# A long real-part transform and a gated feed-forward layer on one core: the factorization of the length changed from 47 x 64 with twiddles to a prime-factor map with folds

## The chip, the core and the metric

One core of a Trainium2 chip runs the whole kernel in one launch. The metric is the device time of the launch in microseconds. TensorE is the matrix engine (PE in the profile), VectorE is DVE, ScalarE is ACT, GpSimd is POOL, and SyncE (SP) issues all DMAs of this kernel.

## The reference

```
X = fft(x, axis=1); X = fft(X, axis=2); a = X.real      # x: 4 x 3008 x 256
h = a.reshape(12032, 256) @ w_in                        # w_in: 256 x 2048
g = h * sigmoid(h)
out = g @ w_out                                         # w_out: 2048 x 256
```

The real part of the two-dimensional transform is even under the reversal of both indices, so only half of the positions along the sequence is computed, together with the sum and the difference that give the mirrored half.

## The kernel before

**The transform along the sequence** has length 3008 = 47 x 64. The first stage (dft47) is a matmul over n1 (47, padded to 48). Two halves of n2 lie beside each other on the partitions, so it works on 96 rows and is block diagonal (ROWS1 = 96). A batch comes in 8 chunks of 4 values of n2 each; before the matmul, positions d and 256 - d are folded by an addition and a subtraction (fold_chunk, L312 to L318). The result goes through a DRAM scratch (a_scr) to change which index lies on the partitions. The second stage (dft64, L382 to L393) takes 24 values of k1, 8 a tile, in two parities, as one float32 matmul of 128 rows and 64 columns for each value and parity, with the twiddle factors in a table (twiddle, 1.5 MB). Its results uv are the operands of the first layer, whose weights have been multiplied by the transform along the 256 positions at the start (transform_weights, L439 to L448). The one column that the fold leaves out (position 128) is computed apart at the start for all batches (L472 to L480 and dft64_mid) and added by DVE from u_mid and e_mid.

**Precision.** The large products are made of three fp32r matmuls, high x high, low x high and high x low (split_product, L395 to L398; in layer2 L427, L429 and L433). ACT rounds the high part, DVE or POOL subtracts it for the low part. The first stage of batch 0 (dft47_first, L370 to L380) is a plain float32 matmul; that of batches 1 to 3 (dft47_chunk, L359 to L368) is a split product, six fp32r matmuls a chunk, with ACT's round_x (L572) and DVE's rest_x (L681) ahead of it. The second stage and the weights' transform are plain float32. The trace shows each float32 matmul as two records, and each fp32r matmul as one.

**The order.** A batch has 48 units: 3 tiles of 482, 512 and 512 positions times 16 slices of the hidden width. Unit r is layer1 (6 matmuls into one of two halves of the PSUM ring), then DVE's make_h (L652 to L658), ACT's silu twice (g and its rounded form, L542 and L544), POOL's split_g (L327), and layer2 (12 matmuls into acc), which TensorE does LAG = 3 units later. A list written by hand (schedule) says after which unit the other jobs stand on TensorE, ACT and DVE: the second stage of the next tile after units 4, 5, 20, 21, 38 and 39, and the first stage's chunks of the next batch after units 8, 11, 14, 17, 23, 26, 29 and 32. POOL folds each chunk five units ahead. Each job takes the next half of the ring, waits until ACT or DVE has freed it (freed) and tells by filled that it is full. SP's queue is in order: in batch() (L279) loads of x, load_a, store_a, store_out and load_mid follow each other, each with its wait.

**The start** is a sequence of its own. SP loads x and the tables, DVE folds, TensorE does the first stage, ACT copies to a_first, SP stores and loads a_scr (L200, L215). Meanwhile the weights are transformed and split. The middle column's weights go by way of DRAM: mid_row to w_mid (L262) to e_mid (L266), then um to mid_rows (L225) to u_mid (L220).

Of the kernel before, what the change touches and what calls it, by code (L numbers as in the profile page):

```python
# [29 lines left out]
N1P = 48  # L30
# [3 lines left out]
GROUPS = 8  # L34
TILES = K1 // GROUPS
WIDTH = [ZERO_COLS + (GROUPS - 1) * N2] + [GROUPS * N2] * (TILES - 1)
# [4 lines left out]
CHUNK = 4  # L41
CHUNKS = HALF // CHUNK
ROWS1 = 2 * N1P
# [5 lines left out]
DFT47_AFTER = [8, 11, 14, 17, 23, 26, 29, 32]  # L49
FOLD_AFTER = {r - 5: c for c, r in enumerate(DFT47_AFTER)}  # L50
ROUND_AFTER = {r - 3: c for c, r in enumerate(DFT47_AFTER)}
REST_AFTER = {r - 2: c for c, r in enumerate(DFT47_AFTER)}
# [22 lines left out]

AM_SLOT, UM_FIRST_SLOT, UV_SLOT, UM_SLOT = CHUNKS, CHUNKS + 1, CHUNKS + 2, CHUNKS + 4
FIRST_SLOT = CHUNKS + 5
assert len(JOBS) % 2 == 0 and CHUNKS % 4 == 0 and UNITS % 2 == 0 and UNITS % LAG == 0


def build(nc, x, x_mid, w_in, w_out, dft47_t, twiddle_t, fold_t, out):
# [6 lines left out]
    a_scr = nc.dram_tensor("a_scr", (BATCH, 2, 2 * K1, HALF, DIM), f32, kind="Internal").ap()  # L88

    with ExitStack() as ctx:  # L90
# [6 lines left out]

        dft47 = sb("dft47", [ROWS1, ROWS1])
        dft47_hi, dft47_lo = sb("dft47_hi", [ROWS1, ROWS1], f32r), sb("dft47_lo", [ROWS1, ROWS1], f32r)
        twiddle = sb("twiddle", [P, K1, 2, N2])  # L100
# [4 lines left out]
        um = sb("um", [BATCH, COLS])  # L105

        with ExitStack() as raw:
            xin = sb("xin", [ROWS1, 4, CHUNK, 2, P], stack=raw)
            xf = sb("xf", [ROWS1, 2, CHUNK, 2, P], stack=raw)
        x_hi = sb("x_hi", [ROWS1, 4, CHUNK, 2, P], f32r)  # L110
        x_lo = sb("x_lo", [ROWS1, 2, CHUNK, 2, P], f32r)
        a_out = sb("a_out", [ROWS1, 2, CHUNK * DIM])
        a_in = sb("a_in", [P, GROUPS, 2, P])

# [11 lines left out]
        fold = sb("fold", [P, 2, 2, P])  # L126
        with ExitStack() as early:
            a_first = sb("a_first", [ROWS1, CHUNKS - 2, CHUNK * DIM], stack=early)
            xm = sb("xm", [N1P, BATCH, N2], stack=early)
            am = sb("am", [P, BATCH, K1], stack=early)  # L130
# [15 lines left out]
        twiddle_loaded = [sem(f"twiddle_loaded{i}") for i in range(2)]  # L146
        win_loaded, dft47_loaded = sem("win_loaded"), sem("dft47_loaded")
        wout_loaded = [sem(f"wout_loaded{i}") for i in range(2)]
        xm_loaded = sem("xm_loaded")
        x_loaded = [sem(f"x_loaded{i}") for i in range(4)]  # L150
        folded = sem("folded")
        dft47_hi_ready, dft47_lo_ready = sem("dft47_hi_ready"), sem("dft47_lo_ready")
        x_hi_ready, x_lo_ready = sem("x_hi_ready"), sem("x_lo_ready")
# [37 lines left out]
        def _(sp):  # L191
            def load_x(b, c):
                sp.dma_start(xin[:, c % 4], x[b, c]).then_inc(x_loaded[c % 4], 16)

            def store_a(b, c, slot, first=False):
                dst = a_scr[b].rearrange("h q (c i) d -> c (h q) (i d)", c=CHUNKS)[c]
                half, _, read, _ = slot
                sp.wait_ge(freed[half], read)
                src = a_first[:, c] if first and c < CHUNKS - 2 else a_out[:, c % 2]
                sp.dma_start(dst, src).then_inc(a_stored[c % 2], 16)  # L200

            def load_a(b, j, before=None):

                src = a_scr[b].rearrange("h (c j k) i d -> c h j i k d", c=2, k=GROUPS)
                stored = (b + 1) * (16 * CHUNKS // 2)
# [4 lines left out]
                for i in range(2 if j == 0 else 0):  # L210
                    sp.wait_ge(a_stored[i], stored)
                for c in range(2):
                    for half in range(2):
                        row = c * N2 + half * HALF
                        sp.dma_start(a_in[row:row + HALF].rearrange("p k s d -> p k (s d)"),  # L215
                                     src[c, half, j]).then_inc(a_loaded, 16)
# [24 lines left out]

            load_x(0, 0)
            sp.dma_start(dft47[:, :], dft47_t).then_inc(dft47_loaded, 16)
            for c in range(1, 4):
                load_x(0, c)
            for c in range(4, 6):
                sp.wait_ge(folded, c - 3)
                load_x(0, c)
            sp.dma_start(fold[:, :, :, :], fold_t).then_inc(fold_loaded, 16)
            sp.dma_start(win[:, 0, :], w_in[0:P, :]).then_inc(win_loaded, 16)  # L250
            for c in range(6, CHUNKS):
                sp.wait_ge(folded, c - 3)
                load_x(0, c)
            sp.dma_start(win[:, 1, :], w_in[P:2 * P, :]).then_inc(win_loaded, 16)
            sp.dma_start(xm[:, :, :], x_mid).then_inc(xm_loaded, 16)
            for c in range(CHUNKS):
                store_a(0, c, ring_slot(c), first=True)
            sp.dma_start(twiddle[:, 0:GROUPS], twiddle_t[:, 0:GROUPS]).then_inc(twiddle_loaded[0], 16)
# [5 lines left out]
            sp.dma_start(twiddle[:, GROUPS:K1], twiddle_t[:, GROUPS:K1]).then_inc(twiddle_loaded[1], 16)  # L264
# [14 lines left out]
            def batch(b, jobs, last):  # L279
                if not last:  # L280

                    sp.wait_ge(filled, b * len(JOBS) + FIRST_SLOT + LAG)
                    for c in range(4):
                        load_x(b + 1, c)
                load_a(b, 2, job_slot(jobs, ("odd", 1), b))
                if not last:
                    for c in range(4):
                        sp.wait_ge(filled, job_slot(jobs, ("dft47", c), b)[3])
                        load_x(b + 1, c + 4)
                        store_a(b + 1, c, job_slot(jobs, ("dft47", c), b))  # L290
                store_out(b, 0)
                if not last:
                    load_mid(b + 1, 0)
                    for c in range(4, CHUNKS):
                        store_a(b + 1, c, job_slot(jobs, ("dft47", c), b))
# [16 lines left out]
        def fold_chunk(eng, ops, b, c, before=None):  # L312
            eng.wait_ge(x_loaded[c % 4], (b * (CHUNKS // 4) + c // 4) * 16 + 16)
            if before:
                eng.wait_ge(filled, before[3])
            lo, hi = xin[:, c % 4, :, 0, :], xin[:, c % 4, :, 1, :]
            ops.tensor_tensor(xf[:, c % 2, :, 0, :], lo, hi, ALU.add)
            ops.tensor_tensor(xf[:, c % 2, :, 1, :], lo, hi, ALU.subtract).then_inc(folded, 1)  # L318

        @block.gpsimd  # L320
        def _(pool):
# [9 lines left out]

            pool.wait_ge(eo_lo_ready, 4)
# [8 lines left out]
            def batch(b, jobs):  # L341
                for at, (kind, arg) in enumerate(jobs):
                    if kind == "unit":
                        split_g(b, arg)
                        c = FOLD_AFTER.get(arg)
                        if c is not None and jobs is JOBS:
# [11 lines left out]
        def _(pe):  # L358
# [80 lines left out]
            def transform_weights(parity, banks):  # L439


                for q in banks:
                    if parity == 0:
                        pe.wait_ge(eo_lo_ready, q + 1)
# [341 lines left out]
```

## Time and profile before

| | |
|---|---|
| runs | 907.92, 908.79, 912.19 us; median 908.79 |
| profiled execution | span 907.4 us from the first to the last instruction, on its one core; no other time is listed for it |
| TensorE | busy 892.7 us (98%), weight loads 735.0 |
| DVE, ACT, POOL | 462.5, 473.8 and 516.8 us (51%, 52%, 57%) |
| DMA | 60.12 MB, 66 GB/s over the span |
| mean granted clock | 0.994 |

A share of busy time counts an engine's instructions whether or not they matter for the end; the chain that ended last follows the work back from the end. Matmuls overlap in the records, so the time that one takes in the stream is read from start to start.

### The profile page before, as it was taken

The page shows a single profiled execution, that of the slowest core. Times are in us where ns is not written, and L with a number is a line of the kernel's source. Part 1 is how long each engine was busy: PE and PEld are TensorE (multiplying, and loading weights), DVE is VectorE, ACT ScalarE, POOL GpSimd, SP SyncE. Part 2 cuts the span into 40 slices and gives each one's busy share as a digit, 9 for nine tenths or more (in the row PEclk, how much of TensorE's full clock was granted, in tenths as well). Part 3 has the DMA queues.
Part 4 walks back from the last instruction along what each step waited for, and adds up shares of the span by engine and source line. Part 5 has one row for each costly group of instructions (what it writes and reads, how often), then busy time and mean ns, then how long its engine had stood idle before and what let it go on. Part 6 is the DMA issues. An engine that isn't in the chain of part 4 may idle for free.

```text
span 907.4 us, 11782 instructions
## 1 busy us (share of the span) xinstructions
PE 892.7 (98%) x4112; PEld 735.0 (81%) x4112; DVE 462.5 (51%) x677; ACT 473.8 (52%) x512; POOL 516.8 (57%) x246
## 2 busy tenths in 40 slices
PE   7899999999999999999999999999999999999998
PEld 2578888888888888888888888888888888888886
DVE  4275554545444555555545555454544544544543
ACT  4365555555454655555454555555544445454553
POOL 0138756656456766765555775665646555555554
PEclk9889999999999999999999999999999999999999
DMA  9883140113206122014203423011420310100101
GB/s 277 256 213 72 46 124 1 36 49 91 47 1 165 46 70 90 18 35 122 47 1 88 100 58 118 7 36 35 105 47 0 84 22 1 44 1 1 47 1 47
DMA packets 33981, 60.12 MB, mean 66 GB/s; under 512 B 5065, under 2 KB 22013, under 8 KB 33537
## 3 DMA queue, kind: packets, MB, share of 16 engines
q1 hardware_dynamic: 33922, 59.34, 23.9%
q8 instruction: 37, 0.61, 0.3%
q14 instruction: 22, 0.18, 0.1%
HBM read 34.37 MB, written 24.95 MB: 65 GB/s over the span
## 4 chain that ended last, share of the span: by engine, by line
PE 95%; DMA 3%; DVE 1%; issue 0%; ACT 0%; SPq 0%; DVEq 0%
PE acc L433 19%; PE acc L427 19%; PE acc L429 19%; PE ring L396 11%; PE ring L397 11%; PE ring L398 11%; PE ring L391 5%; DMA xin<-x_dev 1%; PE ring L376 1%; DMA a_scr<-a_out 1%; DMA a_in<-a_scr 1%; PE ring L459 0%; DVE wo_lo L637 0%; DVE base L652 0%; DVE xf L318 0%
## 5 line engine op out<-in xcount | busy, mean ns | idle before, releaser
L327 POOL TENSOR_TENSOR g_lo<-g,g_hi 128x1024 fp32r<-128x1024 f32 (+1 forms) x192 | 453.8, 2364 | 351.4 <-ACT g_hi L544 351.4
L542 ACT ACTIVATE g<-h 128x1024 f32<-128x1024 f32 (+1 forms) x192 | 200.5, 1044 | 381.0 <-DVE h L657 380.8
L652 DVE SCALAR_TENSOR_TENSOR base<-u_mid,e_mid,ring 128x512 f32<-128x512 f32 (+1 forms) x192 | 141.4, 736 | 320.3 <-PE ring L398 310.9
L433 PE MATMUL acc<-g_lo,wo_hi 128*128 128x512 f32 (+1 forms) x768 | 297.5, 387 | 0.0
L429 PE MATMUL acc<-g_hi,wo_lo 128*128 128x512 f32 (+1 forms) x768 | 297.1, 387 | 0.0
L427 PE MATMUL acc<-g_hi,wo_hi 128*128 128x512 f32 (+1 forms) x768 | 297.0, 387 | 0.0
L544 ACT ACTIVATE g_hi<-h 128x1024 fp32r<-128x1024 f32 (+1 forms) x192 | 197.1, 1026 | 0.0
L433 PEld LDWEIGHTS acc<-g_lo,wo_hi 128*128 128x128 f32 x768 | 144.7, 188 | 28.2
L429 PEld LDWEIGHTS acc<-g_hi,wo_lo 128*128 128x128 f32 x768 | 144.3, 188 | 28.2
L427 PEld LDWEIGHTS acc<-g_hi,wo_hi 128*128 128x128 f32 x768 | 144.3, 188 | 27.9
L656 DVE TENSOR_TENSOR h<-base,ring 128x512 f32<-128x512 f32 (+1 forms) x192 | 130.0, 677 | 19.3
L657 DVE TENSOR_TENSOR h<-base,ring 128x512 f32<-128x512 f32 (+1 forms) x192 | 128.6, 670 | 0.0
L396 PE MATMUL ring<-uv_hi,e_hi 128*128 128x512 f32 (+1 forms) x192 | 77.6, 404 | 0.1
L397 PE MATMUL ring<-uv_hi,e_lo 128*128 128x512 f32 (+1 forms) x192 | 74.6, 388 | 0.0
L397 PE MATMUL ring<-uv_hi,o_lo 128*128 128x512 f32 (+1 forms) x192 | 74.4, 388 | 0.0
L398 PE MATMUL ring<-uv_lo,e_hi 128*128 128x512 f32 (+1 forms) x192 | 74.4, 388 | 0.0
L396 PE MATMUL ring<-uv_hi,o_hi 128*128 128x512 f32 (+1 forms) x192 | 74.4, 388 | 0.0
L398 PE MATMUL ring<-uv_lo,o_hi 128*128 128x512 f32 (+1 forms) x192 | 74.0, 385 | 0.0
L391 PEld LDWEIGHTS ring<-twiddle,a_in 128*128 128x128 f32 x384 | 48.6, 200 | 7.1 <-DMA a_in<-a_scr 4.8
L637 DVE TENSOR_TENSOR uv_lo<-ring,uv_hi 128x512 fp32r<-128x512 f32 (+1 forms) x24 | 16.3, 681 | 71.7 <-ACT uv_hi L533 71.7
L391 PE MATMUL ring<-twiddle,a_in 128*128 128x64 f32 (+1 forms) x384 | 48.0, 281 | 4.3 <-DMA a_in<-a_scr 3.9
L396 PEld LDWEIGHTS ring<-uv_hi,e_hi 128*128 128x128 f32 x192 | 36.2, 189 | 8.2 <-issue 0.7
(50 smaller groups left out, 547.4 us busy)
## 6 DMA issues: line engine op xcount, KB each, us to landing
xin<-x_dev SPq DMA_DIRECT2D x32, 384.0 KB, 5.8
a_in<-a_scr SPq DMA_DIRECT2D x48, 256.0 KB, 4.9
a_scr<-a_out SPq DMA_DIRECT2D x26, 384.0 KB, 3.5
out_t<-out_sb SPq DMA_DIRECT2D x32, 256.0 KB, 3.9
out_t<-out_sb SPq DMA_DIRECT2D x16, 241.0 KB, 2.8
a_scr<-a_first SPq DMA_DIRECT2D x6, 384.0 KB, 9.4
win<-w_in SPq DMA_DIRECT2D x2, 1024.0 KB, 8.4
wout<-w_out SPq DMA_DIRECT2D x2, 1024.0 KB, 7.4
```

The costliest lines, as they stand in the source:

```text
L327: nc.gpsimd.tensor_tensor(g_lo[r % LAG][:, :, 0:WIDTH[j]], g[:, r % 2, :, 0:WIDTH[j]], g_hi[r % LAG][:, :, 0:WIDTH[j]].bitcast(f32), ALU.s ...
L391: last = nc.tensor.matmul(ring[:, half, 0, at:at + n], a_in[:, q, parity, :], twiddle[:, k1, parity, 0:n], start=True, stop=True)
L396: nc.tensor.matmul(dst, w_hi, v_hi, start=start, stop=False)
L397: nc.tensor.matmul(dst, w_lo, v_hi, start=False, stop=False)
L398: return nc.tensor.matmul(dst, w_hi, v_lo, start=False, stop=stop)
L427: nc.tensor.matmul(acc[:, a, 0:WIDTH[j]], wo_hi[:, f, w], g_hi[r % LAG][:, s, 0:WIDTH[j]], start=f == 0, stop=False)
L429: nc.tensor.matmul(acc[:, a, 0:WIDTH[j]], wo_lo[:, f, w], g_hi[r % LAG][:, s, 0:WIDTH[j]], start=False, stop=False)
L433: last = nc.tensor.matmul(acc[:, a, 0:WIDTH[j]], wo_hi[:, f, w], g_lo[r % LAG][:, s, 0:WIDTH[j]], start=False, stop=f == FB - 1)
L542: nc.scalar.activation(g[:, r % 2, :, 0:WIDTH[j]], h[:, r % 2, :, 0:WIDTH[j]], ACT.Silu)
L544: nc.scalar.activation(g_hi[r % LAG][:, :, 0:WIDTH[j]], h[:, r % 2, :, 0:WIDTH[j]], ACT.Silu).then_inc(g_hi_ready, 1)
L652: nc.vector.scalar_tensor_tensor(base[:, r % 2, w], u_mid[j][:, :], e_mid[:, f:f + 1], ring[:, half, 0, w], ALU.mult, ALU.add).then_inc(ba ...
L656: nc.vector.tensor_tensor(h[:, r % 2, 0, w], base[:, r % 2, w], ring[:, half, 1, w], ALU.add)
```

## The change

- The twiddle factors go. Position n of the sequence is 64 n1 + 47 n2 modulo 3008 (points), so that the transform is a product of one of length 47 and one of length 64. The host lays x out accordingly, four signed copies (plus or minus n1, plus or minus n2) of each position and both orders of d.
- Three folds by additions take the place of one: over d (sum_x), over the sign of n2 (even_odd_x) and over n1 (corner_x). For batch 0 DVE does the first two and TensorE does the third by accumulation, 8 matmuls of 128 columns a slot (dft47_first). For the later batches POOL does all three, in the three units from 4 + 3c on for slot c.
- n1 has 24 rows after the fold, times 4 groups of n2: 96 rows, and 24 more (120) where n2 = 32 is carried, in the slots 0 to 3. a_scr has half the size.
- The first stage of batches 1 to 3 is float32 with no split: four parts (two halves of the slots, two kinds), two matmuls of 512 columns each, after the units 18, 19, 30 and 31. round_x and rest_x go.
- The second stage pairs two values of k1 in one matmul of 128 columns (98 for the first pair), 4 instead of 8 for each tile and parity, with one table dft64 (128 KB) for all.
- w_in is loaded in four parts, store and load of the scratch are cut anew, and x is loaded behind a wait for the sum four slots before (xs_ready).

The core of the diff:

```diff
-DFT47_AFTER = [8, 11, 14, 17, 23, 26, 29, 32]
-FOLD_AFTER = {r - 5: c for c, r in enumerate(DFT47_AFTER)}
+GROUPS, SLOTS = 4, 8
+ROWS1 = K1 * GROUPS
+ROWS0 = ROWS1 + K1
+XBUF = 4
+SUM_AFTER = {4 + 3 * c: c for c in range(SLOTS)}
+EVEN_ODD_AFTER = {r + 1: c for r, c in SUM_AFTER.items()}
+CORNER_AFTER = {r + 2: c for r, c in SUM_AFTER.items()}
+DFT47_AFTER = [18, 19, 30, 31]
...
             def load_x(b, c):
-                sp.dma_start(xin[:, c % 4], x[b, c]).then_inc(x_loaded[c % 4], 16)
+                if not isinstance(b, int) or b or c >= XBUF:
+                    sp.wait_ge(xs_ready, b * SLOTS + c - XBUF + 1)
+                n = ROWS0 if c == 0 else ROWS1
+                sp.dma_start(xin[0:n, c % XBUF], x[b, c, 0:n]).then_inc(x_loaded[c % XBUF], 16)
...
+            def load_win(q):
+                w = slice(q * 512, q * 512 + 512)
+                src = w_in.rearrange("(k p) f -> p k f", p=P)
+                sp.dma_start(win[:, :, w], src[:, :, w]).then_inc(win_loaded[q], 16)
...
             load_x(0, 0)
+            sp.dma_start(dft47[:, :, :], dft47_t).then_inc(dft47_loaded, 16)
+            for c in range(1, SLOTS):
                 load_x(0, c)
             sp.dma_start(fold[:, :, :, :], fold_t).then_inc(fold_loaded, 16)
+            sp.dma_start(xm[:, :, :, :], x_mid).then_inc(xm_loaded, 16)
+            sp.dma_start(mid47[:, :, :, :], mid47_t).then_inc(mid47_loaded, 16)
+            load_win(0)
+            store_a_first(0)
+            sp.dma_start(dft64[:, :, :], dft64_t).then_inc(dft64_loaded, 16)
+            load_win(1)
+            store_a_first(2)
+            load_win(2)
+            store_a_first(4)
+            load_win(3)
+            store_a_first(6)
             load_a(0, 0)
...
+        def sum_x(eng, ops, b, c):
+            n = rows(c)
+            eng.wait_ge(x_loaded[c % XBUF], (b * (SLOTS // XBUF) + c // XBUF) * 16 + 16)
+            ops.tensor_tensor(xs[0:n, c % 2], xin[0:n, c % XBUF, :, 0, :], xin[0:n, c % XBUF, :, 1, :],
+                              ALU.add).then_inc(xs_ready, 1)
+        def even_odd_x(eng, ops, b, c):
+            n = rows(c)
+            eng.wait_ge(xs_ready, b * SLOTS + c + 1)
+            ops.tensor_tensor(xeo[0:n, c % 2, 0], xs[0:n, c % 2, 0:2], xs[0:n, c % 2, 2:4], ALU.add)
+            ops.tensor_tensor(xeo[0:n, c % 2, 1], xs[0:n, c % 2, 0:2], xs[0:n, c % 2, 2:4],
+                              ALU.subtract).then_inc(xeo_ready, 1)
...
+            def corner_x(b, c):
+                n = rows(c)
+                pool.wait_ge(xeo_ready, b * SLOTS + c + 1)
+                lo, hi = xeo[0:n, c % 2, :, 0, :], xeo[0:n, c % 2, :, 1, :]
+                dst = xc[c // (SLOTS // 2)][0:n, :, c % (SLOTS // 2), :]
+                nc.gpsimd.tensor_tensor(dst[:, 0:2], lo, hi, ALU.add)
+                nc.gpsimd.tensor_tensor(dst[:, 2:4], lo, hi, ALU.subtract).then_inc(xc_ready, 1)
...
+            def dft47_part(b, q, half, used):
+                part, kind = q // 2, q % 2
+                n = rows(part * SLOTS // 2)
                 pe.wait_ge(freed[half], used)
+                pe.wait_ge(xc_ready, (b - 1) * SLOTS + part * (SLOTS // 2) + SLOTS // 2)
+                for s in range(2):
+                    at = kind * 2 + s
+                    last = nc.tensor.matmul(ring[0:ROWS1, half, s, :], dft47[0:n, at],
+                                            xc[part][0:n, at].rearrange("p i d -> p (i d)"),
+                                            start=True, stop=True)
                 last.then_inc(filled, 1)
...
             def dft47_first(c, half, used):
+                n = rows(c)
+                pe.wait_ge(xeo_ready, c + 1)
                 if used is not None:
                     pe.wait_ge(freed[half], used)
+                for kind in range(2):
+                    for s in range(2):
+                        at = kind * 2 + s
+                        dst = ring[0:ROWS1, half, 0, at * P:at * P + P]
+                        nc.tensor.matmul(dst, dft47[0:n, at], xeo[0:n, c % 2, s, 0], start=True, stop=False)
+                        last = nc.tensor.matmul(dst, dft47[0:n, at + 2 * kind], xeo[0:n, c % 2, s, 1],
+                                                start=False, stop=True)
                 last.then_inc(filled, 1)
...
+            def dft64_tile(j, parity, half, used, tile):
                 if parity == 0:
                     pe.wait_ge(a_loaded, tile * 64 + 64)
                 pe.wait_ge(freed[half], used)
-                for q in range(GROUPS):
-                    k1 = GROUPS * (j % TILES) + q
-                    n = ZERO_COLS if k1 == 0 else N2
-                    at = q * N2 - (N2 - ZERO_COLS if j % TILES == 0 and q else 0)
-                    last = nc.tensor.matmul(ring[:, half, 0, at:at + n], a_in[:, q, parity, :],
-                                            twiddle[:, k1, parity, 0:n], start=True, stop=True)
+                for i in range(PAIRS):
+                    at, n = pair_columns(j % TILES, i)
+                    last = nc.tensor.matmul(ring[:, half, 0, at:at + n], a_in[:, i, parity, :],
+                                            dft64[:, parity, P - n:P], start=True, stop=True)
                 last.then_inc(filled, 1)
...
-            for c in range(CHUNKS):
-                fold_chunk(dve, nc.vector, 0, c, ring_slot(c - 2) if c >= 2 else None)
+            for c in range(SLOTS):
+                if c == 1:
+                    dve.wait_ge(x_zeroed, 1)
+                sum_x(dve, nc.vector, 0, c)
+                if c >= 2:
+                    dve.wait_ge(filled, ring_slot(c - 2)[3])
+                even_odd_x(dve, nc.vector, 0, c)
```

## Rows read from the trace of the kernel before

**Rows 1.** The page: busy time, and by slices of 22.7 us the clock and GB/s.

```profile
PE 892.7 (98%) x4112; PEld 735.0 (81%) x4112; DVE 462.5 (51%) x677; ACT 473.8 (52%) x512; POOL 516.8 (57%) x246
...
PEclk9889999999999999999999999999999999999999
...
GB/s 277 256 213 72 46 124 1 36 49 91 47 1 165 46 70 90 18 35 122 47 1 88 100 58 118 7 36 35 105 47 0 84 22 1 44 1 1 47 1 47
```

**Rows 2.** The page: the chain that ended last, shares of the span by line.

```profile
PE acc L433 19%; PE acc L427 19%; PE acc L429 19%; PE ring L396 11%; PE ring L397 11%; PE ring L398 11%; PE ring L391 5%; DMA xin<-x_dev 1%; PE ring L376 1%; DMA a_scr<-a_out 1%; DMA a_in<-a_scr 1%; PE ring L459 0%; DVE wo_lo L637 0%; DVE base L652 0%; DVE xf L318 0%
```

**Rows 3.** Timeline of TensorE: start us, us, engine, line, operation, tiles, shape.

```profile
85.79 0.39 PE L396 MATMUL ring<-x_hi,dft_hi 96*96 96x512 f32 x1
...
87.17 0.39 PE L396 MATMUL ring<-uv_hi,e_hi 128*128 128x482 f32 x1
...
91.13 0.38 PE L396 MATMUL ring<-uv_hi,e_hi 128*128 128x482 f32 x1
...
95.09 0.38 PE L396 MATMUL ring<-uv_hi,e_hi 128*128 128x482 f32 x1
```

**Rows 4.** The chain in order of time: start us, us, what, number of records.

```profile
139.37 1.73 PE ring L391 x16
...
145.29 1.73 PE ring L391 x16
...
169.39 0.24 PE ring L398
183.03 0.24 PE ring L398
...
222.09 1.73 PE ring L391 x16
```

**Rows 5.** Timeline of TensorE: the middle column's second stage, 4 weight columns.

```profile
32.64 1.01 PE L459 MATMUL ring<-twiddle,am 128*4 128x34 f32 x16 [0.24 <-DMA twiddle<-twiddle_t]
```

**Rows 6.** Timeline of the weight loads: two successive loads at L446.

```profile
25.02 0.19 PEld L446 LDWEIGHTS acc<-win,fold 128*128 128x128 f32 x1 [0.24 <-issue]
25.45 0.19 PEld L446 LDWEIGHTS acc<-win,fold 128*128 128x128 f32 x1 [0.24 <-issue]
```

**Rows 7.** Groups by line and form: count, busy us, mean ns, idle before, releaser.

```profile
L327 POOL TENSOR_TENSOR g_lo<-g,g_hi 128x1024 fp32r<-128x1024 f32 x128 | 307.7, 2404 | 231.7 <-ACT g_hi L544 231.7
...
L327 POOL TENSOR_TENSOR g_lo<-g,g_hi 128x964 fp32r<-128x964 f32 x64 | 146.0, 2284 | 119.8 <-ACT g_hi L544 119.8
...
L317 POOL TENSOR_TENSOR xf<-xin 96x512 f32<-96x512 f32 x24 | 31.0, 1293 | 0.0
```

**Rows 8.** The chain in order of time, in the start.

```profile
10.68 7.29 DMA xin<-x_dev
...
19.34 3.71 PE ring L376 x8
...
24.12 7.25 DMA a_scr<-a_out
...
32.82 6.64 DMA a_in<-a_scr
39.51 6.19 PE ring L391 x32
...
49.21 0.70 PE ring L396
```

**Rows 9.** Timeline of the start: the middle column's DMAs, DVE's first base, unit 3.

```profile
33.31 0.35 SPq L262 DMA_DIRECT2D w_mid<-mid_row  x1
...
39.28 0.39 SPq L266 DMA_DIRECT2D e_mid<-w_mid  x1
...
42.81 0.34 SPq L220 DMA_DIRECT2D u_mid<-mid_rows  x1
...
51.56 0.72 DVE L652 SCALAR_TENSOR_TENSOR base<-u_mid,e_mid,ring 128x482 f32<-128x482 f32 x1 [4.56 <-PE ring L398]
...
57.60 0.48 PE L396 MATMUL ring<-uv_hi,e_hi 128*128 128x482 f32 x1
```

More of the change, by code:

```diff
@@ L368, in dft47_chunk @@
                 last.then_inc(filled, 1)
             def dft47_first(c, half, used):
-                pe.wait_ge(folded, c + 1)
+                n = rows(c)
+                pe.wait_ge(xeo_ready, c + 1)
                 if used is not None:
                     pe.wait_ge(freed[half], used)
-                for q in range(2):
-                    last = nc.tensor.matmul(
-                        ring[0:ROWS1, half, q, :], dft47[:, :],
-                        xf[:, c % 2, 2 * q:2 * q + 2].rearrange("p i s d -> p (i s d)"),
-                        start=True, stop=True)
@@ L380, in dft47_first @@
-                last.then_inc(filled, 1)
-            def dft64(j, parity, half, used, tile):
+                for kind in range(2):
+                    for s in range(2):
[4 more added lines that the diff above has]
+                                                start=False, stop=True)
@@ L442, in transform_weights @@
                 for q in banks:
+                    pe.wait_ge(win_loaded[q], 16)
                     if parity == 0:
@@ L448, in transform_weights, with dft47_mid @@
                     last.then_inc(eo_done, 1)
+            def dft47_mid(slot):
+                half, used, _, _ = ring_slot(slot)
+                pe.wait_ge(freed[half], used)
+                pe.wait_ge(mid47_loaded, 16)
+                pe.wait_ge(xm_folded, 1)
+                for h1 in range(2):
+                    for kind in range(2):
+                        row = h1 * N2 + kind * HALF
+                        for b in range(BATCH):
+                            w = slice(b * K1 // 2, (b + 1) * K1 // 2)
+                            last = nc.tensor.matmul(ring[row:row + HALF, half, 0, w], xm_eo[:, kind, b, :],
+                                                    mid47[:, kind, h1, :], start=True, stop=True)
+                last.then_inc(filled, 1)
             def dft64_mid(slot, tiles):
@@ L750, in tables @@
     return [np.ascontiguousarray(t, np.float32) for t in
-            (dft47.reshape(ROWS1, ROWS1), twiddle.reshape(P, K1, 2, N2), fold)]
+            (dft47.reshape(ROWS0, 6, ROWS1), mid47.reshape(2 * K1 * 2, 2, 2, K1 // 2),
+             dft64.reshape(P, 2, P), fold)]
+FIRST_K2 = (np.arange(N2) + ZERO_COLS) % N2
 def kernel(x, moe_w_in, moe_w_out):
```

312 lines of the change are left out of this document (153 added, 159 removed).

## The prediction

> **What bounds the kernel now.** I read the page first: TensorE is busy for 98% of the span, and its granted clock is full except in two slices near the start [rows 1]. The chain that ended last is TensorE's by the same page: its largest lines are the products of the second layer (L427, L429, L433), the first layer and first stage (L396 to L398), and the second stage (L391) with 5% [rows 2]. So in the steady part only TensorE's own time counts, and every microsecond taken from its stream comes off the total. Before about 57.6 us, where unit 3 starts, the order of DMAs and of DVE counts as well.
>
> The timeline of TensorE then gives prices from start to start, since its matmuls overlap in the records. A unit of 18 matmuls 482 wide takes 95.09 - 91.13 = 3.96 us, and one chunk of the first stage (six fp32r matmuls) takes 87.17 - 85.79 = 1.38 us [rows 3]. In the chain, the ends of two first-stage chunks three units apart are 183.03 - 169.39 = 13.64 us apart, so a unit at 512 columns is (13.64 - 1.38) / 3 = 4.09 us; from one L391 piece to the next are 145.29 - 139.37 = 5.92 us, a unit and one piece of the second stage (a tile's one parity), which is thus 5.92 - 4.09 = 1.83 us [rows 4]. The check is the sum: 64 units x 3.96 + 128 x 4.09 - 3 first layers already done (4.0) + 24 chunks x 1.38 (33.1) + 22 second-stage pieces x 1.83 (40.3) = 846.3 us, and the loop runs from 57.6 to about 904. There is no stall in it to win; only work can be removed.
>
> **Second stage (dft64).** Before, one piece is 8 float32 matmuls of 64 columns, which the trace shows as 16 records in 1.73 us, 0.108 us each [rows 4]; the other 0.10 of the 1.83 us is the change of type there and back, or a little of each record. What limits a record? The piece of tile 0 has two of its 16 records 34 columns wide instead of 64 and takes the same 1.73 us [rows 4]; the same matmul with 4 weight columns instead of 128 takes 1.01 us for 16 records, drain included [rows 5]. So it is the load of 128 float32 weight columns, about 0.11 us, and not the streaming. Wide float32 records hide that load wholly: at L446 (128x128 weights, 512 columns) loads start 25.45 - 25.02 = 0.43 us apart [rows 6]; 0.43 us for 512 columns is 0.84 ns a column. A record of 128 columns thus streams for 0.107 us, as long as its load. The change makes 4 matmuls of 128 columns of the 8, so 8 records; I take the larger of 0.108 and 0.107 for each. Bounds: 0.107 from streaming alone, 0.108 + 0.107 = 0.215 if nothing overlaps. The lower value is taken because the wide records show the load hidden. A piece becomes 8 x 0.108 = 0.86 us and between 0.05 and 0.10 for the type, if the 0.10 falls by half with the records or not at all; at 0.94 it saves 0.89, and 22 pieces in the loop save 19.6 us.
>
> The Trainium skill, "TensorE: Matmul & The Clock Gate", Part 3 (What overlaps and what doesn't), says that a weight load runs beside a matmul in flight only if their row groups differ. Here they never differ, and the spacing at L446 speaks against it; by that rule the pieces would save nothing.
>
> **First stage in the loop (dft47).** Per batch 8 chunks of six fp32r matmuls go, 24 x 1.38 = 33.1 us. In come four parts of two float32 matmuls 512 wide, 4 records x 0.43 = 1.72 us a part [rows 6]; that the rows don't matter is seen at L376, where 96 rows take 3.71 / 8 = 0.46 us a record with the drain [rows 8]. The change of type costs what it costs around the second stage, at most 0.10 us, and I take 0.05. 12 parts x 1.77 = 21.2 us, a saving of 11.9 us. The weights' split at the start goes too.
>
> **The other engines in the loop.** ACT loses the rounding of x and half of its copies, DVE loses the rest of x; both had idle time, so that is worth nothing on the path. What covers the longer fold is POOL's slack. Before, a chunk costs POOL two operations at 1.29 us in one unit. After, a slot costs one 512-element operation (1.29) and four of 256, spread over three units. From 1024 elements at 2.40 us and 512 at 1.29 [rows 7] a 256-element one comes to 1.29 - 256 x 2.17 ns = 0.74 us; bounds 0.65 (half) and 1.29 (as the larger). A unit with two of these costs POOL 2.40 + 1.48 = 3.88 us, where TensorE takes 4.09; at 482 columns 2.28 + 1.48 = 3.76 against 3.96. It fits, narrowly, and the product of g's remainder is read three units later. I cost it at nothing; without that cover it is the second rival. The parts wait for a fold that ended two or three units before (slot 3 after unit 15, part 0 after unit 18), so this new wait should be no idle time. On the sync queue each load of x now waits for a sum that is four slots old, and load_a of the next tile stands behind it; the loads are issued by unit 13, the next tile is wanted at unit 20, and a store or load there lands in a few us. The stores of a and loads of a move half the bytes; they are hidden now and stay hidden.
>
> **The start.** The chain of before: the last x chunks land at 10.68 + 7.29 = 18.0, the last store of a is issued at 24.12 and takes 7.25, the last load of a takes 6.64 to 39.5, then come the second stage and the middle column, and unit 0 starts at 49.2 [rows 8]. After its wait for a_in TensorE goes at its lower clock (the second and third slices of the page [rows 1]): the 32 records of L391 take 6.19 us there [rows 8], not 2 x 1.73.
>
> After: x is 3.2 MB as before and must come 96 to 276 KB later, since the tables of the first stage grew. A slot is 16 records of 128 columns, 16 x 0.107 = 1.7 us, against 3.71 us for two chunks before: equal, and so is DVE's work a slot (1024 elements a partition), so the first stage ends near 22.3 us; before, it ended at 19.34 + 3.71 = 23.05, held up by the late x. Up to the last store of a the queues must move 7.7 MB (x 3.2, w_in 2.1, a 1.6, tables and the rest 0.8) where it was 9.2 MB in 29.4 us; at the page's 256 to 313 KB a us (the second slice of [rows 1]; 9.2 MB in 29.4 us) that store lands between 27 and 32, I take 29. a_in is half as large; four issues and the landing put it at 33.5. TensorE itself arrives there at 22.3 + 6 banks x 1.72 + 1.0 (middle column's first stage) + 0.9 (its second) and some 0.4 of hand-overs = 34.9. So the wait for a_in goes, and with it the low clock. The second stage takes 1.9, the copies of uv and the rest of the middle column 1.8, unit 0 starts at 38.6.
>
> What is late next is the vector for the middle column: w_mid is issued at 33.31, its successor e_mid only at 39.28, the load of u_mid at 42.81, and DVE's first base waits for TensorE until 51.56 [rows 9]. After, w_mid goes out behind load_a, near 31. Its store had 2.5 MB of a_in and twiddle beside it and now has 0.5 MB; I take 3 of the 6 us. u_mid is then issued at 37.5 and, with the 4.8 us left over, lands at 42.3; the bound with the old 9.5 us for the chain is 45. From there DVE's sequence (base, h, e_lo, wo_lo) is as long as before: 57.6 less 51.56. So the start gives back 51.56 - 42.3 = 9.3 us; bounds 6.5 and, if TensorE is the limit, 11.7.
>
> **Sum.** 19.6 + 11.9 + 9.3 = 40.8 us. From the span of 907.4 that leaves 866.6; the median of the runs is 1.4 above the span, so 868.0 us, and the half of an execution outside the span does not change.
>
> **Rivals.** First, weight loads are not hidden behind short streams. A record of the second stage then takes 0.215 us, a piece 1.8 as before, and the 19.6 us are not won; in the start 64 small matmuls (128 records) pay some 0.08 each, 10 us. Result 898. For it: nothing shows a 128-column float32 stream. Against: 34 columns cost what 64 do. The skill's rule gives this outcome. Chance 0.05.
>
> Second, POOL falls behind. In units 4 to 27 TensorE needs 12 x 3.96 + 12 x 4.09 + 4 x 0.94 + 2 x 1.77 = 103.9 us and POOL's splits 12 x 2.28 + 12 x 2.40 = 56.2, which leaves 47.7 for eight folds, 6.0 each; mine is 1.29 + 4 x 0.74 = 4.3. At the upper bound of five times 1.29 it is 6.45, 4 us too much a batch, 12 in all: 880. Chance 0.06.
>
> Third, on the other side: the same place, but with folds so slow that POOL sets the pace outright. The gain of 40.8 us is gone when POOL adds 13.6 us a batch: (47.7 + 13.6) / 8 = 7.7 us a fold, nearly twice mine, and a little more for the lead that three g buffers give. For it: the operands are strided and cross-buffered; against: the 512-element fold was strided too and took 1.29 with DVE busy. At 9 us a fold it adds 3 x 24.3 = 73 us: 941. Chance 0.02.
>
> Fourth, the start gives nothing, because u_mid or w_in is late by as much as was won: 877. Chance 0.07.
>
> **How the numbers follow.** The forecast has 0.80. Its own spread is the start (2.4 us better to 3 worse) and a few tenths a segment for changes of type (34 segments, 3 us). The range goes from 861 to 881, so it takes in the fourth rival and POOL at its bound. A difference of about 0.5% is what a measurement of this kernel tells from none. Faster by more: 0.96 (all but the third and an unnamed stall); same 0.02; slower 0.02.
>
> **What would show it.** L391 pieces of 8 records in about 0.9 us; 12 parts of 4 records 0.43 apart; unit 0 starting near 38.6 with the clock full from 10 us on; DVE's first base near 42; POOL busy some 555 us and no wait of TensorE for g_lo or xc. It is wrong if L391's pieces stay near 1.8, if TensorE idles between units 4 and 30, or if the first base still starts after 46.

## The result, and the profile after

The changed kernel takes 882.58 us (median of 4 runs, 881.75 to 883.22) against 908.36 us before, a ratio of 0.972 with an interval of 0.9695 to 0.9745. The profiled execution took 882.52 us, its span is 880.7 us. Forecast were 868.0 us with a range of 861 to 881: the sign is right, and 14.6 us are missing.

The page of the changed kernel, busy time, clock and the chain by line (L483, L485 and L489 are the second layer now, L452 to L454 the first, L447 the second stage of the transform, L414 its first):

```profile
PE 868.3 (99%) x3912; PEld 705.4 (80%) x3912; DVE 435.5 (49%) x660; ACT 435.4 (49%) x474; POOL 558.9 (63%) x321
...
PEclk9999999999999999999999999999999999999999
...
PE acc L483 20%; PE acc L489 20%; PE acc L485 20%; PE ring L452 10%; PE ring L453 10%; PE ring L454 10%; PE ring L414 2%; PE ring L447 2%; PE acc L503 1%; PE ring L429 1%; PE ring L430 1%; DMA xin<-x_dev 0%; PE ring L529 0%; DVE wo_lo L691 0%; DVE base L706 0%
```

TensorE is still nearly always busy, and the two slices at the lower clock [rows 1] are gone. So the missing time is no wait. The second layer, which the change doesn't touch, has a larger share than in [rows 2], but the span is shorter; shares alone don't show whether its matmuls changed.

The chain in order of time, to hold against [rows 4]:

```profile
35.94 0.91 PE ring L447 x8
...
115.38 1.72 PE ring L414 x4
121.30 1.72 PE ring L414 x4
...
127.21 0.89 PE ring L447 x8
...
132.29 0.89 PE ring L447 x8
```

Eight records of 128 columns take 0.89 us, four of 512 take 1.72: both pieces are what was forecast. But from 115.38 to 121.30 are 5.92 us, and less the 1.72 that is a unit of 4.20 us, not 4.09. The timeline of TensorE says the same of a unit that has no piece beside it, and shows that the units of 482 columns have kept their 3.95:

```profile
87.29 0.39 PE L452 MATMUL ring<-uv_hi,e_hi 128*128 128x482 f32 x1
...
91.24 0.39 PE L452 MATMUL ring<-uv_hi,e_hi 128*128 128x482 f32 x1
...
141.42 0.40 PE L452 MATMUL ring<-uv_hi,e_hi 128*128 128x512 f32 x1
...
145.62 0.40 PE L452 MATMUL ring<-uv_hi,e_hi 128*128 128x512 f32 x1
```

In 145.62 - 141.42 = 4.20 us go 18 matmuls, 0.233 us each, where [rows 4] gives 4.09 / 18 = 0.227. It is so in most units: of those of 512 columns that the trace has with all their 18 matmuls, 82 of 101 take 4.20 us, and in the kernel before 82 of 98 take 4.07 to 4.09. There are 128 units of 512 columns: 128 x 0.11 = 14.1 us. That is nearly all of the missing time, and it lies in instructions whose code, shapes and number are the same in both kernels.

The start, from the timelines of SP, DVE and TensorE, against [rows 9]:

```profile
31.03 0.24 SPq L289 DMA_DIRECT2D w_mid<-mid_row  x1
32.41 0.38 SPq L292 DMA_DIRECT2D e_mid<-w_mid  x1
...
36.06 0.36 SPq L243 DMA_DIRECT2D u_mid<-mid_rows  x1
```

```profile
41.96 0.72 DVE L706 SCALAR_TENSOR_TENSOR base<-u_mid,e_mid,ring 128x482 f32<-128x482 f32 x1 [2.94 <-DMA u_mid<-mid_rows]
```

```profile
47.78 0.49 PE L452 MATMUL ring<-uv_hi,e_hi 128*128 128x482 f32 x1
```

The first base starts at 41.96 (42.3 forecast) and now waits for the load of u_mid, no more for TensorE. Unit 3 starts 57.60 - 47.78 = 9.8 us sooner.

### The profile page after: what moved, and what is told of

Same layout as the page of the kernel before. It is cut to its first block, busy times and chain, and to the rows that moved or that the text cites. A ratio compares the mean times of both kernels' runs of the same rounds, so it can differ in the third digit from the quotient of the medians.

```text
span 880.7 us, 11289 instructions
## 1 busy us (share of the span) xinstructions
PE 868.3 (99%) x3912; PEld 705.4 (80%) x3912; DVE 435.5 (49%) x660; ACT 435.4 (49%) x474; POOL 558.9 (63%) x321
## 4 chain that ended last, share of the span: by engine, by line
PE 96%; DVE 1%; issue 1%; DMA 0%; ACT 0%; DVEq 0%; ACTq 0%
PE acc L483 20%; PE acc L489 20%; PE acc L485 20%; PE ring L452 10%; PE ring L453 10%; PE ring L454 10%; PE ring L414 2%; PE ring L447 2%; PE acc L503 1%; PE ring L429 1%; PE ring L430 1%; DMA xin<-x_dev 0%; PE ring L529 0%; DVE wo_lo L691 0%; DVE base L706 0%
## 5 line engine op out<-in xcount | busy, mean ns | idle before, releaser
L483 PE MATMUL acc<-g_hi,wo_hi 128*128 128x512 f32 (+1 forms) x768 | 301.6, 393 | 0.0
L485 PE MATMUL acc<-g_hi,wo_lo 128*128 128x512 f32 (+1 forms) x768 | 299.3, 390 | 0.0
L489 PE MATMUL acc<-g_lo,wo_hi 128*128 128x512 f32 (+1 forms) x768 | 299.2, 390 | 0.0
L489 PEld LDWEIGHTS acc<-g_lo,wo_hi 128*128 128x128 f32 x768 | 144.7, 188 | 32.4
L485 PEld LDWEIGHTS acc<-g_hi,wo_lo 128*128 128x128 f32 x768 | 144.7, 188 | 30.3
L483 PEld LDWEIGHTS acc<-g_hi,wo_hi 128*128 128x128 f32 x768 | 144.5, 188 | 30.5
L452 PE MATMUL ring<-uv_hi,e_hi 128*128 128x512 f32 (+1 forms) x192 | 83.1, 433 | 1.0 <-DVE h L711 0.8
L452 PE MATMUL ring<-uv_hi,o_hi 128*128 128x512 f32 (+1 forms) x192 | 75.2, 392 | 0.0
L454 PE MATMUL ring<-uv_lo,e_hi 128*128 128x512 f32 (+1 forms) x192 | 75.0, 390 | 0.0
L454 PE MATMUL ring<-uv_lo,o_hi 128*128 128x512 f32 (+1 forms) x192 | 74.5, 388 | 0.0
L452 PEld LDWEIGHTS ring<-uv_hi,e_hi 128*128 128x128 f32 x192 | 36.3, 189 | 11.7 <-issue 3.9
L453 PEld LDWEIGHTS ring<-uv_hi,e_lo 128*128 128x128 f32 x192 | 36.4, 190 | 9.4 <-issue 3.4
L454 PEld LDWEIGHTS ring<-uv_lo,o_hi 128*128 128x128 f32 x192 | 36.2, 188 | 8.0
```

The lines of the kernel that those rows point to most:

```text
L452: nc.tensor.matmul(dst, w_hi, v_hi, start=start, stop=False)
L453: nc.tensor.matmul(dst, w_lo, v_hi, start=False, stop=False)
L454: return nc.tensor.matmul(dst, w_hi, v_lo, start=False, stop=stop)
L483: nc.tensor.matmul(acc[:, a, 0:WIDTH[j]], wo_hi[:, f, w], g_hi[r % LAG][:, s, 0:WIDTH[j]], start=f == 0, stop=False)
L485: nc.tensor.matmul(acc[:, a, 0:WIDTH[j]], wo_lo[:, f, w], g_hi[r % LAG][:, s, 0:WIDTH[j]], start=False, stop=False)
L489: last = nc.tensor.matmul(acc[:, a, 0:WIDTH[j]], wo_hi[:, f, w], g_lo[r % LAG][:, s, 0:WIDTH[j]], start=False, stop=f == FB - 1)
```

## The experiments: where the units lose 0.11 us

The two kernels differ in the size of the tiles that are allocated ahead of the operands of the units. Tiles begin at multiples of 32 bytes in a partition of the on-chip memory, in the order of their allocation. In a matmul the weights are the operand that is loaded first and stays, and the moving operand is the one that is streamed past it. This is arithmetic over the program's allocations, as byte addresses modulo 256:

```
                     weights (e, o, wo)   moving operands (uv of 512, g)   distance
before                      0                         0                        0
changed                   128                       224                       96
```

The operands uv of the 482-column tile are left out of the table: each is 1928 bytes long and pushes the next one off, so they lie at four distances, 32, 96, 128 and 192, in the kernel before, and no kernel here has all of them at 0.

The distance of the moving operands to the weights became the theory in the end, but not at first. The first four kernels tested the alignment of the moving operands alone. Each kernel only inserts a tile that nothing uses; the arithmetic is untouched.

### Moving operands back on 64 bytes (e1, e2, e3), and off it in the kernel before (e4)

```diff
         a_in = sb("a_in", [P, PAIRS, 2, P])
+        pad = sb("pad", [P, 8])
```

That is e1; e2 has 24 words instead of 8, e3 has the 8 words behind out_sb, and e4 is the same line in the kernel before.

> The changed kernel with 32 unused bytes a partition ahead of u_mid, so that every moving operand of the split products (uv and g, rounded and rest) begins at a multiple of 64 bytes in its partition, as in the kernel before; in the changed kernel all of them begin 32 bytes past one. Theory (placement): the 2304 matmuls of 512 columns in the units go back from 233.3 to 227.1 ns from start to start, 2304 x 6.2 ns = 14.3 us; the time falls from 882.6 to 868.3 us, and the matmuls of 482 columns stay at 219.7 ns. Rival (work): the longer spacing comes from what the change does beside the stream (POOL's longer fold, the float32 pieces between the units); then nothing moves, 882.6 us.

> As the one before with 96 bytes instead of 32: the moving operands begin at an odd multiple of 64 bytes instead of a multiple of 128. Theory (placement, 64-byte lines: 2048 bytes then lie in 32 lines and not in 33): the same 868.3 us and 227 ns. Rival (the line is 128 bytes long): 2048 bytes touch 17 lines instead of 16, and the spacing stays above 227, toward 233 ns and 882.6 us.

> The changed kernel with the 32 bytes put behind out_sb: only g's parts, the moving operands of the second layer (12 of the 18 matmuls of a unit), are back on 64 bytes, uv stays 32 past. Theory (each matmul pays for its own moving operand): 128 x 12 x 6.2 ns = 9.5 us come back, 873.1 us; the spacing is 227 in the second layer and 233 in the first. Rival (a state of the whole stream, or the first layer alone sets it): all of the 14.3 us or nothing, 868.3 or 882.6 us.

> The kernel before with 32 unused bytes ahead of u_mid, nothing else changed: uv and g lie 32 bytes past a multiple of 64. Theory (placement): 908.4 + 14.3 = 922.7 us, 233 ns at 512 columns, 220 at 482. Rival (work of the change): no difference, 908.4 us.

Measured, with the ratio to the kernel before (907.74 us on that chip): e1 882.19 us, 0.9716 (0.9700 to 0.9733); e2 881.01, 0.9705 (0.9689 to 0.9721); e3 881.43, 0.9707 (0.9691 to 0.9724); e4 921.28, 1.0144 (1.0126 to 1.0162). The timeline of TensorE in e1, and then in e4, at the first matmul of successive units:

```profile
141.45 0.40 PE L453 MATMUL ring<-uv_hi,e_hi 128*128 128x512 f32 x1
145.65 0.40 PE L453 MATMUL ring<-uv_hi,e_hi 128*128 128x512 f32 x1
```

```profile
156.73 0.39 PE L397 MATMUL ring<-uv_hi,e_hi 128*128 128x512 f32 x1
160.93 0.39 PE L397 MATMUL ring<-uv_hi,e_hi 128*128 128x512 f32 x1
```

e4 slows the old kernel's unit to 4.20 us by a shift of 32 bytes, 13.5 us in all: placement alone is able to do it. Yet e1 to e3 brought nothing at 512 columns, where the unit still takes 4.20 us (e2 is 1.2 us faster than e1 through its units of 482 columns, more on them at the end). So the theory of 64-byte lines fell: alignment of the moving operand is not what decides, unless something else in the changed kernel holds the stream as well.

### The weights' place too (e5 to e8)

e5 puts weights and moving operands where they lay before, modulo 4096; e6 the moving operands only. e7 and e8 go the other way, in the kernel before.

```diff
 e5:
         dft64 = sb("dft64", [P, 2, P])
+        pad_w = sb("pad_w", [P, 480])
...
         a_in = sb("a_in", [P, PAIRS, 2, P])
+        pad = sb("pad", [P, 488])
...
         out_sb = sb("out_sb", [P, 4, 512])
+        pad_g = sb("pad_g", [P, 512])
 e6: no pad_w, and pad of 968
 e7 (before):
         a_in = sb("a_in", [P, GROUPS, 2, P])
+        pad = sb("pad", [P, 32])
 e8 (before):
         twiddle = sb("twiddle", [P, K1, 2, N2])
+        pad = sb("pad", [P, 32])
```

> The changed kernel with three gaps (1920 bytes ahead of e_hi, 1952 ahead of u_mid, 2048 behind out_sb), so that weights (e, o, wo) and moving operands (uv, g) of the split products lie at the same addresses modulo 4096 as in the kernel before. Aligning the moving operands alone brought nothing, but pushing them off in the kernel before cost 13.5 us. Theory (placement, the weights' included: in the changed kernel they begin 128 bytes past a multiple of 256, before at a multiple of 256): 227 ns at 512 columns and 868.3 us. Rival (work: the moving operand's alignment is needed but not enough, and POOL's fold or the float32 pieces hold the stream at 233 ns): 881 to 883 us.

> As the one before, but the weights stay where the changed kernel has them (128 bytes past a multiple of 256), and only uv and g have the addresses of the kernel before. Theory (weights' place counts): 233 ns, 881 to 883 us. Rival (the moving operand's place counts, in a modulus wider than the 128 bytes tried): 227 ns, 868 us.

> The kernel before with 128 unused bytes ahead of u_mid: uv and g still begin at multiples of 128, but no more at one of 256, the weights stay at multiples of 256. Theory A (moving operand and weights must lie at the same place modulo 256): 233 ns, 922 us. Theory B (weights' own place counts, moving operands need 64 bytes): 227 ns, 908 us.

> The kernel before with 128 unused bytes ahead of e_hi: weights and moving operands both 128 past a multiple of 256, their distance unchanged. Theory A (their relation counts): 227 ns, 908 us. Theory B (the weights' own place counts): 233 ns, 922 us. If neither of the two shifts changes anything, placement modulo 256 isn't what holds the changed kernel at 233 ns.

Measured (kernel before 908.01 us; e6 and e7 have two executions each, those of e7 at 917.81 and 923.35 us): e5 867.92 us, 0.9560 (0.9520 to 0.9599); e6 882.10, 0.9717 (0.9666 to 0.9768); e7 920.58, 1.0141 (1.0077 to 1.0204); e8 910.35, 1.0019 (0.9997 to 1.0041). Successive units on TensorE's timeline in e5, in e7 and in e8:

```profile
140.34 0.39 PE L455 MATMUL ring<-uv_hi,e_hi 128*128 128x512 f32 x1
144.42 0.39 PE L455 MATMUL ring<-uv_hi,e_hi 128*128 128x512 f32 x1
```

```profile
157.09 0.39 PE L397 MATMUL ring<-uv_hi,e_hi 128*128 128x512 f32 x1
161.28 0.39 PE L397 MATMUL ring<-uv_hi,e_hi 128*128 128x512 f32 x1
```

```profile
188.54 0.39 PE L397 MATMUL ring<-uv_hi,e_hi 128*128 128x512 f32 x1
192.62 0.39 PE L397 MATMUL ring<-uv_hi,e_hi 128*128 128x512 f32 x1
```

e5 gets the 4.08 us unit back with all of the changed kernel's work in it, so POOL's fold and the float32 pieces don't lengthen it. e6 has uv and g at the same addresses as e5 and only the weights, with the tiles up to a_in, elsewhere; its unit takes 4.20 us, and it is 882.10 - 867.92 = 14.2 us slower in the same set of runs. e7 shifts one side by 128 bytes and the unit goes to 4.19; e8 shifts both and it stays at 4.08. Neither side's own place counts, their distance does: theory A of e7.

### The smallest cure, and half of it (e9, e10)

```diff
 e9:
         a_in = sb("a_in", [P, PAIRS, 2, P])
+        pad = sb("pad", [P, 40])
 e10:
         out_sb = sb("out_sb", [P, 4, 512])
+        pad = sb("pad", [P, 40])
```

> The changed kernel with 160 unused bytes ahead of u_mid and nothing else: uv and g then begin 128 bytes past a multiple of 256, where the weights e, o and wo already begin; the distance between them is a multiple of 256, but 256 more than a multiple of 512. Theory (what counts is the distance of the moving operand to the weights modulo 256): 227 ns at 512 columns, 14.3 us less than the changed kernel, 868.3 us. Rival (modulo 512 or more, as all fast layouts so far also had it): 233 ns, 882 us.

> The same 160 bytes behind out_sb, so that only g's parts have the distance of 256 to their weights and uv has not. Theory (each matmul pays for its own pair of operands): 12 of 18 matmuls a unit come back, 9.5 us, 873 us, with 227 ns in the second layer and 233 in the first. Rival (the pair of a weight load and the matmul that runs beside it, or the stream as a whole): all or nothing, 868 or 882 us.

e9: 868.40 us, 0.9567 (0.9537 to 0.9597), with units of 4.08:

```profile
142.38 0.39 PE L453 MATMUL ring<-uv_hi,e_hi 128*128 128x512 f32 x1
146.46 0.39 PE L453 MATMUL ring<-uv_hi,e_hi 128*128 128x512 f32 x1
```

So 160 unused bytes a partition are worth 14.2 us, 882.58 less 868.40, and this version and e5 are the fastest of the study, both faster than the two kernels given. (The two times are of different sets of runs, in which the kernel before took 908.36 and 907.82 us.) Distances tried, modulo 256: 0 gives 0.227 us a matmul (before, e5, e8, e9); 32, 96, 128 and 192 give 0.233 (e4, the changed kernel, e1 and e6 and e7, e2). The multiple of 256 in e9 is an odd one, so it need not be one of 512.

e10 came out between its two theories: 878.99 us, 0.9685 (0.9646 to 0.9724), 3.6 us back and not 9.5. Its timeline of TensorE over one unit:

```profile
138.03 0.40 PE L453 MATMUL ring<-uv_hi,e_hi 128*128 128x512 f32 x1
...
139.44 0.39 PE L484 MATMUL acc<-g_hi,wo_hi 128*128 128x512 f32 x1
...
141.52 0.39 PE L484 MATMUL acc<-g_hi,wo_hi 128*128 128x512 f32 x1
...
142.20 0.40 PE L453 MATMUL ring<-uv_hi,e_hi 128*128 128x512 f32 x1
```

The six matmuls of the first layer, whose distance is still wrong, take 139.44 - 138.03 = 1.41 us, 0.235 each. The nine after them take 2.08 us, 0.231 each, although their distance is right, and only the last three reach 0.68 / 3 = 0.227. The mean over 85 such units is the same: 0.235 us, 0.231 and 0.226. The slow spacing is carried over some nine matmuls. So a matmul doesn't only pay for its own pair of operands, and the rival that the stream is all or nothing is wrong too. What the carrying is made of stays open.

### The rival that the paddings leave, other engines' tiles

A gap ahead of u_mid moves not only uv and g against the weights, but all that VectorE, ScalarE and GpSimd read and write behind it (base, h, g). So their accesses could be what slows TensorE. The end of the changed kernel has a stretch without them. POOL's last operation ends at 869.91 + 2.40 = 872.31 us and ACT's next begins at 874.82; the row of the stretch gives its length, busy time (and count) of PE, PEld, DVE, ACT and POOL, the granted clock, the DMA share and GB/s:

```profile
872.32:874.80 2.48, 2.48 (x12) 2.02 (x11) 0.00 (x0) 0.00 (x0) 0.00 (x0) 1.00 0.00 0
```

```profile
872.52 0.40 PE L483 MATMUL acc<-g_hi,wo_hi 128*128 128x512 f32 x1
...
874.62 0.40 PE L483 MATMUL acc<-g_hi,wo_hi 128*128 128x512 f32 x1
```

No other engine and no DMA is at work, and nine matmuls still take 874.62 - 872.52 = 2.10 us, 0.233 each. The last units of e10, where no first layer stands between and g's distance is right, go at the fast spacing:

```profile
865.31 0.39 PE L484 MATMUL acc<-g_hi,wo_hi 128*128 128x512 f32 x1
...
872.79 0.39 PE L484 MATMUL acc<-g_hi,wo_hi 128*128 128x512 f32 x1
```

These are 33 matmuls in 7.48 us, 0.227 each. So the spacing follows TensorE's own operands, with no other engine needed.

### The price of the unpaired second stage (e11), and POOL's slack (e12)

Both on e9's layout. e11:

```diff
-                    last = nc.tensor.matmul(ring[:, half, 0, at:at + n], a_in[:, i, parity, :],
-                                            dft64[:, parity, P - n:P], start=True, stop=True)
+                    for lo, hi in ((0, n - N2), (n - N2, n)):
+                        last = nc.tensor.matmul(ring[:, half, 0, at + lo:at + hi], a_in[:, i, parity, :],
+                                                dft64[:, parity, P - n + lo:P - n + hi], start=True, stop=True)
```

> On the layout of the first kernel of this set, the second stage goes back to 8 matmuls of 64 columns a piece (the same table and weights, each pair of k1 in two matmuls). Theory (a float32 record of 64 columns is bound by its load of 128 weight columns, one of 128 columns hides it): 16 records x 0.112 instead of 8 x 0.112, 22 pieces x 0.89 = 19.7 us more, and up to 1.8 us in the start: 889 us. Rival (streaming sets the time, or short matmuls pay load and stream one after the other): the number of columns is the same, so 868 us, or 868 + 22 x 8 x 0.056 = 878 us.

e11: 888.25 us (0.9785, 0.9755 to 0.9816), 19.9 us more than e9. The chain has the old length of a piece back, for the same columns:

```profile
129.09 1.73 PE ring L449 x16
...
134.99 1.73 PE ring L449 x16
```

A record of 64 columns takes 1.73 / 16 = 0.108 us and one of 128 takes 0.89 / 8 = 0.111. Neither rival fits. At 64 columns the load of the 128 weight columns is the limit, since records with 4 weight columns are shorter [rows 5]. At 128 columns the stream takes as long by itself, as the middle column's second stage in the changed kernel shows, with 4 weight columns:

```profile
38.19 1.91 PE L529 MATMUL ring<-dft,am 128*4 128x128 f32 x16 [0.47 <-DVE uv_lo L691]
```

The next matmul starts at 40.03, so a record takes 1.84 / 16 = 0.115 us. Pairing therefore got what there was: at 512 columns a record costs 0.84 ns a column [rows 6], no less than a 128-column one.

e12 repeats every operation of POOL's fold, ahead of the original, into an unused tile (here for the sum; the two others alike):

```diff
             eng.wait_ge(x_loaded[c % XBUF], (b * (SLOTS // XBUF) + c // XBUF) * 16 + 16)
+            if extra:
+                extra(c, 0, xin[0:n, c % XBUF, :, 0, :], xin[0:n, c % XBUF, :, 1, :])
```

> On the same layout, POOL does every operation of the fold of batches 1 to 3 twice (the second result goes to an unused tile): 8.5 us a slot instead of 4.25. The prediction's budget was 47.7 us for eight slots ahead of TensorE; 68 us are 20.3 too many a batch, 61 in all, less the lead of POOL in each batch (some 4 us): theory (POOL's slack covers the fold only narrowly): 868 + 49 = 917 us, and TensorE idle before L489 between units 4 and 30. Rival (POOL is far from the path): 868 to 872 us.

e12: 900.07 us (0.9913, 0.9883 to 0.9943), 31.7 us more than e9 and less than the 49 expected. The stretches of e12 with the fold of a batch in them and without, POOL's share above all:

```profile
65.00:170.00 105.00, 99.08 (x432) 78.82 (x431) 48.88 (x74) 47.89 (x52) 104.81 (x92) 1.00 0.13 39
170.00:245.00 75.00, 73.59 (x323) 58.71 (x322) 35.28 (x53) 38.18 (x40) 48.84 (x28) 1.00 0.14 43
```

POOL is busy for 104.81 of the first 105 us: it is the bound there, as the second and third rival had it. The waits of TensorE for it (us in all, times, longest) are:

```profile
PE acc L502 <- POOL g_lo L364: 19.6, 31, 0.8
```

The expectation's size was off because its budget added up mean durations. On POOL's timeline successive operations start sooner than their duration says:

```profile
113.64 0.77 POOL L353 TENSOR_TENSOR xeo<-xs 120x256 f32<-120x256 f32 x1
114.33 0.77 POOL L354 TENSOR_TENSOR xeo<-xs 120x256 f32<-120x256 f32 x1
115.02 2.29 POOL L364 TENSOR_TENSOR g_lo<-g,g_hi 128x964 fp32r<-128x964 f32 x1
117.24 1.48 POOL L371 TENSOR_TENSOR dump<-xeo 120x256 bf16<-120x256 f32 x2
```

A 256-element operation costs 0.69 us, not 0.74, and a split 2.22, not 2.28. With 0.69, some 1.25 for the 512-element one (107.50 to 108.76 on the same timeline) and 0.06 less a split, a batch needs 8 x 8.02 + 12 x 2.22 + 12 x 2.34 = 118.9 us against 103.9, 15 too many, and 31.7 / 3 = 10.6 was paid; the other 4.4 are about the lead that the expectation had allowed.

## Why the prediction was wrong, and where it was right

**The step that failed** is the one that let the units keep their price. "There is no stall in it to win; only work can be removed" and the term of 128 units at 4.09 us took it that untouched instructions cost what they cost before. The matmuls of 512 columns went from 0.227 to 0.233 us, 14.1 us over the program, because the change resized tiles that are allocated ahead (the twiddle table went, x's tiles and the first stage's table changed) and so moved the weights and the moving operands to another distance modulo 256. Shown by e4 and e7 (put into the kernel before: 13.5 and 12.6 us more), by e5 and e9 (taken out of the changed one: 14.7 and 14.2 us less), and by e8 (both sides moved: no difference clear of noise, interval 0.9997 to 1.0041). None of the four rivals had it, and the range stood on known terms only.

**Second stage.** Right: the larger of load and stream, which are nearly equal here. With the placement put right (e9) a piece takes 5.01 - 4.08 = 0.93 us with its surroundings, by the start of two pieces a unit apart (0.94 forecast), and e11 gave the 19.9 us back:

```profile
128.45 0.89 PE ring L448 x8
...
133.46 0.89 PE ring L448 x8
```

The first rival, loads that are not hidden, is refuted by the 0.89 us of 8 records. So is the rule of the Trainium skill that was weighed there ("TensorE: Matmul & The Clock Gate", Part 3, What overlaps and what doesn't), at least for full-height loads in a stream like this one.

**First stage in the loop.** Right: in e9 a part takes 5.82 - 4.08 = 1.74 us, 1.77 forecast, so the changes of type cost hardly anything; twelve parts are 20.9 us against 33.1:

```profile
116.81 1.72 PE ring L415 x4
122.63 1.72 PE ring L415 x4
```

**POOL.** Right that it fits, with 256-element operations of 0.73 to 0.75 us (0.74 forecast). The groups by form of the changed kernel:

```profile
L340 POOL TENSOR_TENSOR xs<-xin 96x512 f32<-96x512 f32 x12 | 15.5, 1293 | 0.0
...
L347 POOL TENSOR_TENSOR xeo<-xs 96x256 f32<-96x256 f32 x12 | 8.8, 733 | 0.0
```

No row has TensorE waiting for g_lo or for xc. e12 shows that the slack is real but ends before twice the work. The third rival's point, at which the gain is gone, was 7.7 us a fold and a little more for the lead; e12 spent some 8.0 and still kept 7.7 of the 39.4 us, so the point lies above that.

**The start.** The first base moved by 51.56 - 41.96 = 9.6 us (9.3 forecast), but that the number came out so near is in part luck. u_mid was issued 1.4 us sooner than forecast (36.06, not 37.5), because its chain from w_mid on was shorter, and landed 41.96 - 36.06 = 5.9 us later, where 4.8 had been left for it. The wait for a_in is gone and with it the two slices at the lower clock. The first stage ended at 23.4 us instead of 22.3: until 11.95 us two of its records took 0.43 us from start to start, afterwards 0.22, though the granted clock reads 1.00 in both stretches. Unit 0 began at 40.03 us, not at 38.6. Of the pieces after units 4 and 5 little arrived: TensorE waited 0.34 and 0.81 us for DVE there, as the waits in its timeline say:

```profile
56.29 1.16 PE L447 MATMUL ring<-dft,a_in 128*128 128x128 f32 x8 [0.34 <-DVE h L711]
...
58.27 0.49 PE L452 MATMUL ring<-uv_hi,e_hi 128*128 128x482 f32 x1 [0.81 <-DVE h L711]
```

The first wait was there before as well, the second is new. Unit 3 starts 9.82 us sooner than in the kernel before, and the unit behind the two pieces 73.84 - 63.46 = 10.38 us sooner, so they gave 0.56 us and not 1.78. That is a miss of 1.2 us: in the first units the sequence of DVE, not TensorE, sets the pace.

**The sum.** The terms of the change were forecast as 40.8 us. With the placement put right they are 907.82 - 868.40 = 39.4 us in the same set of runs; the changed kernel as given gets 25.8. Read singly, from the rows of e9 and of the start, they are 22 x 0.90 = 19.8, 12.2 and 9.6 us, less the 1.2: 40.4. The 1 us between the two sums is not traced; it is less than the executions of one kernel differ by.

## What to carry to other kernels

When a change resizes or drops a tile, compare the addresses of the operands of the hot matmuls before and after, not only the instructions: here the distance between the weights and the moving operand, modulo 256 bytes, was worth 2.7% of a unit of 512 columns and 1.6% of the kernel. Read the price of an untouched unit in the new trace first; if it moved, the change's own terms can all be right and the sum still wrong. Price small operations by start to start where an engine runs them back to back, since durations overstate them.

## What was not expected of the hardware

In these kernels, TensorE's fp32r matmuls of 128 rows and 512 columns, each with a new weight load, follow each other in 0.227 us if weights and moving operand lie a multiple of 256 bytes apart in their partitions, and in 0.233 us at the other distances tried (32, 96, 128, 192). After matmuls at the slow spacing about nine more are slow (e10).

At 482 columns the step of 0.11 us a unit isn't there: the unit takes 3.95 to 3.96 us in the kernel before, where g lies at distance 0, and in the changed one, where it lies at 96. But the width isn't indifferent to placement. In e2 it takes 3.93:

```profile
90.06 0.38 PE L453 MATMUL ring<-uv_hi,e_hi 128*128 128x482 f32 x1
93.99 0.38 PE L453 MATMUL ring<-uv_hi,e_hi 128*128 128x482 f32 x1
```

Over 64 such units 0.02 us are about the 1.2 us by which e2 was faster than e1, whose unit takes 3.95. What an arrangement with all of uv at distance 0 would give at this width was not tried.

The Trainium skill, "SBUF — State Buffer", section "SBUF: two separate sides", says that TensorE's port never waits on anyone, and that on the engine side only the pair shared by VectorE and GpSimd makes contention. The trace agrees as far as other engines go: with all of them idle the slow spacing is still 0.233 us. But the place of TensorE's own two operands changes its rate by 2.7%, whoever else is at work. Whether it is a conflict of these two reads or something else was not tried and stays open.
